# Two of three parts of the gate terms laid out by DMA transfers between rows of SBUF instead of by TensorE

### What is the reference?

```python
for t in range(S):                                   # S = 768
    m_new = np.maximum(f_gate[:, :, t] + m, i_gate[:, :, t])
    f_stab = np.exp(f_gate[:, :, t] + m - m_new)
    i_stab = np.exp(i_gate[:, :, t] - m_new)
    m = m_new
    C = f_stab * C + i_stab * outer(v_t, k_t)
    n = f_stab * n + i_stab * k_t
    denom = np.maximum(np.abs(n @ q_t), 1.0)
    y[:, :, t] = sigmoid(o_gate_t) * (C @ q_t) / denom
x = moe2(moe(y))                                     # token and channel mixing, large products
```

### What does the change do?

For parts 1 and 2 SyncE issues nine transfers each from `M` and `A` (16 rows in SBUF) to rows of `part_x` (SBUF), three for each of the three copies. TensorE's products for these parts (those of chunk 0 remain, as `put_first`) and ScalarE's two copies for part 2 are gone. VectorE zeroes the lower 64 rows of `part_x` once. Part 1's transfers stand in SyncE's order behind the first two chunks' loads and ahead of chunk 2's; part 2's stand between chunk 2's gate load and its q and k loads, and wait for the third scan. The PSUM banks of the weights move, and with them some waits.

```diff
--- before.py
+++ after.py
@@ -219,9 +219,9 @@
     w1_arg = sem("w1_arg")
     dec_ready = sem("dec_ready")
     decm_ready = sem("decm_ready")
-    placed = sem("placed")
+    placed = [sem(f"placed{p}") for p in range(3)]
     w_turned = sem("w_turned")
-    part_kept = sem("part_kept")
+    part_padded = sem("part_padded")
     part_h_ready = sem("part_h_ready")
     part_r_ready = sem("part_r_ready")
     part_m_ready = sem("part_m_ready")
@@ -292,14 +292,11 @@
     GATE_PARTS = ((0, 1), (1, 3), (3, NC))
     PART_OF = [p for p, (c0, c1) in enumerate(GATE_PARTS) for c in range(c0, c1)]
 
-    def part_banks(p):
+    placed_bank = bank(HD, 0)[0:MK, 0:3 * T].rearrange("p (c t) -> p c t", t=3 * T)
+
+    def weight_bank(p):
         c0, c1 = GATE_PARTS[p]
-        n = c1 - c0
-        split_at = min(n, 2)
-        wbank = bank(EX if p else HD, 1)[:, 3 * T if p == 2 else 0:]
-        xs = [(a, z, bank(EX if p == 2 else HD, i)[0:MK, 0:(z - a) * 3 * T].rearrange("p (c t) -> p c t", t=3 * T))
-              for i, (a, z) in enumerate(((c0, c0 + split_at), (c0 + split_at, c1))) if z > a]
-        return xs, wbank[:, 0:3 * G * n]
+        return bank(EX if p == 2 else HD, 1)[:, 0:3 * G * (c1 - c0)]
 
     TOK_HI = {1: (0, 1), 2: (2, 3), 3: (4, 5)}
     TOK_PARTS = {1: (0, 1), 2: (2, 3), 3: (4,), 4: (5,)}
@@ -444,12 +441,29 @@
         sp.wait_ge(turned_zeroed[1], 2)
         load_turned(1)
         load_gate(1)
+        def put_parts(p):
+
+            c0, c1 = GATE_PARTS[p]
+            sp.wait_ge(m_ready, p + 1)
+            x = part_x[:, 0:c1 - c0, :]
+            chunks = lambda t: t[:, c0 * L:c1 * L].rearrange("g (c l) -> g c l", l=L)
+            for k in range(3):
+                lower, upper = (slice(r, r + G) for r in (k * G, BOFF + k * G))
+                sp.dma_start(x[lower, :, 0:T], chunks(M)[:, :, 0:T]).then_inc(placed[p], 16)
+                sp.dma_start(x[upper, :, 0:T], chunks(M)[:, :, T:L]).then_inc(placed[p], 16)
+                sp.dma_start(x[upper, :, T:], chunks(A)).then_inc(placed[p], 16)
+
+        sp.wait_ge(part_padded, 1)
+        put_parts(1)
         for c in range(2, NC):
             sp.wait_ge(ks_ready, c - 1)
             sp.wait_ge(v1_ready, c - 1)
             load_rows(c)
             sp.wait_ge(opened, c - 1)
             load_gate(c)
+            if c == 2:
+                sp.wait_ge(part_r_ready, 2)
+                put_parts(2)
             sp.wait_ge(sc_ready, c - 1)
             sp.wait_ge(carrier_ready, c - 1)
             load_turned(c)
@@ -703,7 +717,7 @@
         def weights(p):
             c0, c1 = GATE_PARTS[p]
             act.wait_ge(w_turned, p + 1)
-            act.activation(W[:, :, c0 * G:c1 * G], part_banks(p)[1].rearrange("p (w n) -> p w n", w=3), ACT.Exp).then_inc(w_ready, 1)
+            act.activation(W[:, :, c0 * G:c1 * G], weight_bank(p).rearrange("p (w n) -> p w n", w=3), ACT.Exp).then_inc(w_ready, 1)
 
         def decays(c, b):
             act.wait_ge(e_ready, B * c + b + 1)
@@ -745,10 +759,6 @@
             if c and c + 1 < NC:
                 v_columns(c + 1)
             if c == 0:
-                act.wait_ge(w_turned, 3)
-                for c0, c1, x in part_banks(2)[0]:
-                    n = c0 - GATE_PARTS[2][0]
-                    act.activation(part_x[0:MK, n:n + c1 - c0, :], x, ACT.Copy).then_inc(part_kept, 1)
                 weights(2)
             if c + 2 < NC:
                 act.wait_ge(ma_ready, 3 * PART_OF[c + 2] + 3)
@@ -912,11 +922,11 @@
 
             c0, c1 = GATE_PARTS[p]
             n = c1 - c0
-            if p < 2:
-                dve.wait_ge(placed, p + 1)
-                x = part_banks(p)[0][0][2]
+            if p == 0:
+                dve.wait_ge(placed[0], 1)
+                x = placed_bank
             else:
-                dve.wait_ge(part_kept, 2)
+                dve.wait_ge(placed[p], 144)
                 x = part_x[0:MK, 0:n, :]
             h, r, m = (t[0:MK, 0:n, :] for t in (part_h, part_r, part_m))
             dve.tensor_copy(h, x).then_inc(part_h_ready, 1)
@@ -990,6 +1000,7 @@
         dve.tensor_copy(selb[:, :].rearrange("g (b s) -> g b s", b=B), inb[:, :].unsqueeze(2).broadcast_to([G, B, T])).then_inc(selb_ready, 1)
         dve.wait_ge(masks_ready, 2)
         three_parts(0)
+        dve.memset(part_x[0:BOFF, :, :], 0.0).then_inc(part_padded, 1)
         sums(1)
         maxima(1)
         sums(2)
@@ -1158,30 +1169,20 @@
             return ins
 
 
-        def put_parts(p):
-            c0, c1 = GATE_PARTS[p]
-            xs, w = part_banks(p)
-            pe.wait_ge(m_ready, p + 1)
-            if p == 1:
-                pe.wait_ge(part_r_ready, 1)
-            if p == 2:
-                pe.wait_ge(exp_ready, B * p)
-            for a, z, x in xs:
-                m = M[:, a * L:z * L].rearrange("g (c u t) -> g c u t", u=U, t=T)
-                for u in range(U):
-                    pe.matmul(x[:, :, 0:T], place[:, u, :], m[:, :, u, :], start=(u == 0), stop=(u == U - 1))
-                ins = pe.matmul(x[:, :, T:], place[:, 1, :], A[:, a * L:z * L].rearrange("g (c t) -> g c t", t=L), start=True, stop=True)
-            ins.then_inc(placed, 1)
+        def put_first():
+            x = placed_bank[:, 0, :]
+            pe.wait_ge(m_ready, 1)
+            for u in range(U):
+                pe.matmul(x[:, 0:T], place[:, u, :], M[:, u * T:(u + 1) * T], start=(u == 0), stop=(u == U - 1))
+            pe.matmul(x[:, T:], place[:, 1, :], A[:, 0:L], start=True, stop=True).then_inc(placed[0], 1)
 
         def turn_weights(p):
             c0, c1 = GATE_PARTS[p]
             n = c1 - c0
-            w = part_banks(p)[1]
+            w = weight_bank(p)
             pe.wait_ge(w0_arg, p + 1)
             pe.wait_ge(w1_arg, p + 1)
             pe.wait_ge(decm_ready, p + 1)
-            if p == 1:
-                pe.wait_ge(exp_ready, B)
             for c in range(n):
                 for b in range(B):
                     for u in range(U):
@@ -1296,7 +1297,7 @@
                 ins.then_inc(wide_ready, 1)
 
         pe.wait_ge(place_set, 2)
-        put_parts(0)
+        put_first()
         pe.wait_ge(selb_ready, 1)
         turn_weights(0)
         pe.wait_ge(turned_loaded[0], 64)
@@ -1308,16 +1309,16 @@
         pe.wait_ge(mask_step, 2)
         pe.wait_ge(eyes_ready, 1)
         exponents(MA[:, 0, :])
-        put_parts(1)
         pe.wait_ge(ones_set, 2)
         pe.wait_ge(ks_padded, 2)
         pe.wait_ge(state_zeroed, 1)
         pe.wait_ge(ks_ready, 1)
         pe.wait_ge(v1_ready, 1)
         gains(0)
+        pe.wait_ge(w_ready, 1)
         turn_weights(1)
-        pe.wait_ge(part_r_ready, 2)
         pe.wait_ge(p_ready, B)
+        pe.wait_ge(w_ready, 2)
         products(0)
         pe.wait_ge(ma_ready, 6)
         pe.wait_ge(eyes_ready, 2)
@@ -1328,7 +1329,7 @@
         pe.wait_ge(updated, U)
         pe.wait_ge(carrier_ready, 1)
         carries(0, (St[0], St[1]))
-        put_parts(2)
+        pe.wait_ge(exp_ready, 2 * B)
         turn_weights(2)
         with pe.Fori(0, (NC - 2) // 2):
             for j in (1, 0):
```

### What did one profiled run look like?

How to read it: one execution, slowest core, us unless ns; L and a number is a source line. 1 busy time by engine, 2 the same in 40 slices (tenths; PEclk the granted TensorE clock), 3 DMA queues, 4 the chain that set the end, 5 groups by cost and what they waited for, 6 DMA issues and landing times.

```text
span 345.1 us, 8188 instructions
## 1 busy us (share of the span) xinstructions
PE 326.9 (95%) x3384; PEld 313.4 (91%) x3384; DVE 171.8 (50%) x355; ACT 137.8 (40%) x252; POOL 144.1 (42%) x172
## 2 busy tenths in 40 slices
PE   3898688999999999999999999999999999999996
PEld 2786578999999999999999999988899988899996
DVE  8956557746343154315331541159863339943432
ACT  8425739635431043104310433158931037931110
POOL 7662979787840060006000106516773124823230
PEclk9966969999999999999999999999999999999999
DMA  5988678503340001000200001300000100010002
GB/s 147 270 241 310 215 210 183 172 0 96 123 120 2 0 16 75 0 0 11 80 0 0 0 2 32 137 0 1 2 0 22 38 0 3 0 58 2 0 21 95
DMA packets 11547, 23.16 MB, mean 67 GB/s; under 512 B 1184, under 2 KB 7072, under 8 KB 11520
## 3 DMA queue, kind: packets, MB, share of 16 engines
q1 hardware_dynamic: 11520, 22.78, 22.4%
HBM read 20.81 MB, written 1.97 MB: 66 GB/s over the span
## 4 chain that ended last, share of the span: by engine, by line
PE 85%; DVE 4%; ACT 3%; issue 3%; POOL 2%; DMA 2%; SPq 0%; POOLq 0%; ACTq 0%; DVEq 0%
PE expo L1157 16%; PE score L1157 12%; PE head L1157 6%; PE head L1411 4%; PE head L1410 4%; PE head L1409 4%; PE gain L1157 3%; PE gain L1364 2%; PE gain L1221 2%; PE expo L1462 2%; PE expo L1461 2%; PE expo L1460 2%; PE score L1411 2%; PE score L1409 2%; PE score L1410 2%
## 5 line engine op out<-in xcount | busy, mean ns | idle before, releaser
L629 POOL COPY X<-x2c 128x960 f32<-128x960 f32 x4 | 3.9, 986 | 82.6 <-DVE x2c L1070 82.6
L803 ACT ACTIVATE hidh<-expo 128x384 fp32r<-128x384 f32 x32 | 15.7, 492 | 45.1 <-PE expo L1157 45.1
L1157 PE MATMUL expo<-uh,ch1h 128*128 128x384 f32 x96 | 32.7, 340 | 0.0
L1157 PE MATMUL expo<-ul,ch1h 128*128 128x384 f32 x96 | 32.1, 335 | 0.0
L1040 DVE SCALAR_TENSOR_TENSOR hidl<-expo,hidh 128x384 fp32r<-128x384 f32 x32 | 17.8, 557 | 26.5 <-ACT hidh L803 26.5
L1409 PE MATMUL head<-ch2h,hidh 128*128 128x320 f32 x96 | 30.2, 314 | 0.0
L1411 PE MATMUL head<-ch2h,hidl 128*128 128x320 f32 x96 | 29.7, 309 | 0.0
L1410 PE MATMUL head<-ch2l,hidh 128*128 128x320 f32 x96 | 29.6, 309 | 0.0
L656 POOL TENSOR_TENSOR gtl<-tmp,gth 128x384 fp32r<-128x384 f32 x14 | 14.8, 1063 | 28.7 <-ACT gth L870 28.7
L870 ACT ACTIVATE gth<-tmp 128x384 fp32r<-128x384 f32 x14 | 7.3, 525 | 37.6 <-DVE tmp L1120 37.6
L1157 PE MATMUL expo<-uh,ch1l 128*128 128x384 f32 x64 | 21.4, 334 | 0.0
(11 more groups left out here) (307 smaller groups left out, 1048.8 us busy)
## 6 DMA issues: line engine op xcount, KB each, us to landing
stage<-w_sgT_dram SPq DMA_DIRECT2D x3, 768.0 KB, 4.2
kr<-kn_dram SPq DMA_DIRECT2D x6, 320.0 KB, 4.9
kt<-kT_dram SPq DMA_DIRECT2D x12, 160.0 KB
qt<-qT_dram SPq DMA_DIRECT2D x12, 160.0 KB
vr<-vn_dram SPq DMA_DIRECT2D x6, 320.0 KB, 6.3
X<-on_dram SPq DMA_DIRECT2D x6, 320.0 KB, 5.7
stage<-w_ch_dram SPq DMA_DIRECT2D x3, 640.0 KB, 4.3
out_dram<-yo SPq DMA_DIRECT2D x12, 160.0 KB, 1.8
```

Source lines behind the costliest of these rows:

```text
L803: act.activation(hidh[:, f, :], WIDE[wide_n(0, f) % 3][:, 0:CK], ACT.Relu).then_inc(hi_ready, 1)
L1157: ins = pe.matmul(bank, a, x, start=(n == 0), stop=(n == len(terms) - 1))
```

### How long did it take before?

| what | value |
|---|---|
| three runs | 348.77 us median (345.51 to 355.54) |
| profiled execution, its own time | 346.88 us |
| its span | 345.1 us |
| TensorE busy | 326.9 us (95%) |
| VectorE, ScalarE, GpSimd busy | 171.8, 137.8, 144.1 us |
| granted TensorE clock, 9-17, 17-25, 25-31, 31-39 us | 1.00, 0.57, 0.70, 0.80 |
| share of the DMA engines, 17-25, 25-31, 31-39 us | 0.87, 0.98, 0.67 |
| one load's issue on SyncE, 5 to 9 us | 0.33 to 0.49 us |
| smallest loads (48 KB, alone at the start), issue to landing | 1.9 us |
| `three_parts(2)` on VectorE, then the state update behind it | 28.19 us, 31.47 us |
| GpSimd idle before that update's decay | 8.27 us, to 32.12 us |

### Faster or slower?

Slower: a run takes 2.9% more time than it did.

The changed kernel takes 356.73 us (median of 4; 356.13 to 359.5) against 347.94 us for the kernel before on the same chip. The ratio is 1.029, with a 95% interval of 1.020 to 1.038; it leaves out one execution of the kernel before (355.54 us) that fell in the chip's slower state, and is therefore above the quotient of the two medians, 1.025. That is slower, and outside the forecast range. The profiled execution took 356.35 us with a span of 354.6 us, 9.5 us more than the span before.

What follows compares the result with a forecast made beforehand. From 10 to 32 us it took TensorE, nearly gapless, and the gates and states passed between VectorE and GpSimd as the bound; a +0.5 us sum from later states, plus 0.2 us for late loads, gave 349.5 us (346.3 to 353.5).

Steps and rivals of the forecast that it cites:

- there is slack until 33 us and about 37 us, but it is thin, so I add 0.2 us: SyncE: chunk 2's q and k loads and the token weights are issued about 7 us late, costing 0.2 us.
- a danger of up to 5 us: Near 40 us: late token weights and rows stall ScalarE and TensorE for up to 5 us.
- Nine issues at about 0.38 us: SyncE, part 1's transfers: nine issues at about 0.38 us each end near 14.7 us.
- The second scan ends at 10.92; with the zeroing I take 11.3: VectorE: zeroing the padding ahead of the second scan moves its end from 10.92 to 11.3 us.
- The loads already queued hold the DMA engines: DMA engines, share 0.99 until 17 us: queued loads delay part 1's transfers, the last landing near 17 us.
- The splitting of part 1: VectorE: splitting would end near 19.8 us; chunk 1's exponents start 1.1 us late, first state update and third scan 2 us.
- the placing products: TensorE's chain loses the placing of part 1 (1.15 us) and part 2 (1.66 us), at most 2.8 us.
- the fastest outcome: Part 1's transfers land by 15.5 us, TensorE's 2.8 us are really gained, and the kernel takes 346.3 us.

Runs made afterwards that it cites:

- part 2 alone: Against the kernel before: part 2 placed by transfers, part 1 by TensorE's products as before, VectorE's zeroing kept; 355.45 us, ratio 1.016 (1.009 to 1.024).
- part 1 alone: Against the kernel before: part 1 placed by transfers, part 2 by TensorE's products and ScalarE's copies as before; 351.05 us, ratio 1.005 (1.001 to 1.010).

### Why was the prediction wrong?

The forecast was no change, 349.5 us (346.3 to 353.5). Measured: 356.73 against 347.94 us, 2.9% slower (2.0 to 3.8).

- **The main cause is what stood behind the new transfers in SyncE's order, not the transfers' own data.** SyncE issues in order. Part 2's nine transfers wait for the third scan and then take 6.6 us to issue (25.23 to 31.79), and chunk 2's q and k loads, 1.5 MB of token weights and all later loads stand behind them. Those q and k loads were issued at 31.89 us instead of 18.09. The DMA engines moved 85 GB/s from 17 to 31 us instead of 281. TensorE had been only 0.5 us late at chunk 2's exponents; chunk 2's scores then waited 4.95 us for q. The kernel before with nothing changed but a wait that held these loads until 28.2 us took 355.03 us against 347.76, 7.3 us or 2.0% slower (1.1 to 3.0); that run shows the cause by itself. With the same loads issued by ScalarE, all else as in the change, chunk 2's scores no longer waited, and the loss was 1.6% (0.7 to 2.5) instead of 2.9% (2.0 to 3.8); these intervals overlap, so this run supports the cause and does not prove it.
- **The step that failed: "there is slack until 33 us and about 37 us, but it is thin, so I add 0.2 us".** This is the late issue of chunk 2's q and k loads and of the token weights. It was foreseen, and late loads were named as a danger of up to 5 us, but all that is slower by over 2% got a chance of 0.07 and the sum took 0.2 us; held alone for 10.1 us these loads cost 7.3 us. Three things were missed. The delay in the change was 13.8 us, not 7. The slack was read off the time at which the scores ran, as if a load were there when issued; with part 2 alone by transfers, q and k were issued from 26.58 us and scores waited for them until 33.48. And the loads behind them were not followed: in that kernel chunk 3's q and k, issued just behind the token weights, bias and the loads of chunk 3's rows and gates, kept the scores waiting 3.02 us more, to 46.22.
- **"Nine issues at about 0.38 us" was mis-sized.** That was the price of a large load. These short transfers between rows took 0.59 us each, with 0.64 us from one to the next, and some over 1 us; nine took 6.9 us for part 1, not 3.4.
- **"The second scan ends at 10.92; with the zeroing I take 11.3" was 1.4 us short (12.71).** The 0.54 us of zeroing moved the subtraction behind it to the time of a GpSimd product, and it took 1.49 us instead of 0.41. In the run with part 1 alone that product began at 11.18 instead of 10.26, and the subtraction behind the same zeroing took 0.41 again.
- **"The loads already queued hold the DMA engines" did not hold the transfers.** The share of 0.99 until 17 us was that of the kernel before, in which the loads of chunk 2's rows were issued from 12.00 us on; the change puts these behind the transfers, at 19.82, and the share fell to 0.75 from 9 to 17 us and 0.12 from 17 to 19. The splitting began 1.3 us after the last issue. The mechanism exists: with three transfers instead of nine, and those loads right behind, the last was used 4.2 us after its issue.
- **The splitting of part 1 then came 6.0 us late (21.01 against 14.96), not 2, but this alone is cheap.** With only part 1 by transfers it was as late, and the kernel took 351.05 us against 349.48, 0.5% (0.1 to 1.0). In the whole change it does more, since the third scan stands behind it: the scan ends at 25.15 instead of 19.28, and part 2's transfers and the held loads move with it. Part 2 alone costs 1.6% (0.9 to 2.4), part 1 alone 0.5%, both together 2.9%.
- **What was right:** TensorE does get rid of the placing products. Between the start of chunk 1's exponents and of the next gains it needed 6.2 us instead of 8.7, and 1.7 us of this are part 2's placing. That gain stood ahead of a wait and was lost in it.
- **Several delays lie side by side.** With chunk 2's q and k loads put ahead of part 2's transfers, the scores started at 32.46 us, but the product with the states then waited 5.83 us for an update behind part 2's splitting, and the loss was still 1.5% (0.7 to 2.4).
- **A slip in the sums:** the forecast starts from 348.77 us, and the fastest outcome, with 2.8 us gained, was put at 346.3 instead of 346.0. Nothing hangs on it.

The Trainium skill, "DMA: Bandwidth & Descriptors", section "Issuing engines are not separate DMA queues", says that issuing from several engines saves only the sequencer's issue time, which it calls usually small beside the transfer. For one of these transfers the trace does not contradict it (0.59 us of issue, 2.3 us in the median from issue to landing), but for nine in a row it does: 6.9 us of issuing stood before 1.3 us from the last issue to use.

What stays open is the rest of the loss that the hold leaves. In the changed kernel TensorE is 5.5 us late at chunk 2's scores and 8.5 us late at chunk 4's exponents. The clock is a candidate for these 3 us: from 31 to 49 us the granted clock was 0.50 (1.2 GHz), against 0.78 before, and a set of 64 score products took 1.99 us instead of 1.67. It had fallen by 31 us, before the idle of 33.6 to 38.6, after four microseconds in which TensorE was busy for 3.6. How much of the 9.5 us is the slower clock was not measured by itself. The stretches in which TensorE waits for nothing that the profile shows don't explain it: up to chunk 4's exponents they were as long in sum before (5.6 us) as after (5.1 us), though two of them, 3.4 and 1.7 us, now lie between chunk 2's scores and chunk 3's exponents. The waits that the moved PSUM banks bring were not tested apart; in the trace the one on the weights costs 0.43 us at 17.05, ahead of a wait of 4.65 us.

### What carries over to other kernels?

A transfer put into a queue that issues in order must be priced with everything behind it. List the loads behind it, add the wait for its input and the issue time of all its pieces, and ask for each load when its data are needed less its time to land; an empty stretch on the DMA engines after a change is the sign that a load was held back. A wait that the profile shows on one engine may be the cheap one: here the 5.2 us on VectorE cost about 1.6 us by the medians (0.3 to 3.4) when they were alone, and the hold that appears only as a later start in SyncE's queue cost 7.3 us.

### What was not expected of the hardware?

- Issuing a transfer of 8 to 24 KB between rows of SBUF took 0.59 us on SyncE, while a load of 160 KB from HBM took 0.33 us: the issue time did not follow the bytes. From issue to landing they took 1.8 to 3.7 us. The Trainium skill, "DMA: Bandwidth & Descriptors", section "Anatomy of one DMA — SWDGE (gpsimd) path", gives a fixed cost of about 2.0 us for a transfer that GpSimd issues. These were issued by SyncE, which that figure doesn't cover; their median, 2.3 us, is near it.
- The same VectorE subtraction (16x256) took 0.41 us alone and 1.40 to 1.49 us when a GpSimd product of 128x640 elements had started just before it.
- Chunk 2's q and k loads, 640 KB in all, were used 5.1 us after the last of them was issued (33.47 to 38.59) although the DMA engines had been nearly idle before. The token weights, 1.5 MB, were issued right behind them from 33.51 us; whether these slowed them was not tested. The same 5.3 us came with part 2 alone by transfers (28.16 to 33.48) and with the loads only held (29.64 to 34.98), with the token weights right behind in both.
